# A clamp that reads PSUM, weight remainders on GpSimd, and a reordered beginning in a fused retention, mixer and MLP kernel

## The diff under test

Three things. First, the subtraction in `reduce_angle` writes its result back into the PSUM bank of the angles, and the clamp reads it there and writes `turn`; TensorE reuses the bank after the clamp and no longer after the subtraction. Second, the six `token_low` of the chunk loop run on GpSimd, each at the start of its turn of the loop, and `carry_state` moves one place later there. Third, the beginning: VectorE computes the two `theta_low` ahead of `finish_x(1)`, TensorE makes `theta(0)` in two halves with `scores(2)` between them and `keys_values(2)` behind, `turn_x(0)` moves forward, and five small filling matmuls stand where there were four in two places.

```diff
             def decay_keys(g):
                 pool.wait_ge(chunk_in[g % NQ], 16 * (g // NQ + 1))
+                if g == 2:
+                    pool.wait_ge(theta_lo, 2)
...
+            def token_low(p, third):
+                at = slice(third * THIRD, (third + 1) * THIRD)
+                pool.wait_ge(tok_hi, 3 * (1 - p) + third + 1)
+                pool.tensor_tensor(tw[:, p % 2, 1, at], raw[:, W_RAW[p], at], f32(tw[:, p % 2, 0, at]),
+                                   ALU.subtract).then_inc(tok_lo, 1)
...
             decay_keys(0)
             decay_keys(1)
+            carry_state(1)
             for g in range(NG):
-                if g + 1 < NG:
-                    carry_state(g + 1)
+                if 3 <= g < 9:
+                    token_low(1 - (g - 3) // 3, (g - 3) % 3)
+                if 2 <= g and g + 2 < NG:
+                    decay_keys(g + 2)
+                x_low(g)
                 if g < 2:
-                    x_low(g)
+                    decay_keys(g + 2)
                 if g + 2 < NG:
-                    decay_keys(g + 2)
-                if g >= 2:
-                    x_low(g)
+                    carry_state(g + 2)
...
-                dve.scalar_tensor_tensor(out=t, in0=fold[:, g % 2, :], scalar=-ROUND, in1=bank(BK_THETA + g % 2),
+                turns = bank(BK_THETA + g % 2)
+                dve.scalar_tensor_tensor(out=turns, in0=fold[:, g % 2, :], scalar=-ROUND, in1=turns,
                                          op0=ALU.add, op1=ALU.subtract).then_inc(frac_ready, 1)
                 dve.wait_ge(frac_ready, g + 1)
-                dve.tensor_scalar(t, t, 0.5, -0.5, ALU.min, ALU.max).then_inc(angle_ready, 1)
+                dve.tensor_scalar(t, turns, 0.5, -0.5, ALU.min, ALU.max).then_inc(angle_ready, 1)
...
-            for g in range(NG + 2):
-                if 0 <= g - 2:
-                    reduce_angle(g - 2)
-                if g < 2:
-                    finish_x(g)
-                if g == 1:
-                    for i in range(2):
-                        theta_low(i)
+            finish_x(0)
+            weigh(1)
+            advance_inner(1)
+            advance_outer(1)
+            for i in range(2):
+                theta_low(i)
+            finish_x(1)
+            weigh(2)
+            advance_inner(2)
+            advance_outer(2)
+            for g in range(2, NG + 2):
+                reduce_angle(g - 2)
...
-                if 3 <= g < 9:
-                    token_low(1 - (g - 3) // 3, (g - 3) % 3)
...
-                    pe.wait_ge(prob_ready, g)
+                    pe.wait_ge(prob_ready, g + 1 if g == 2 else g)
...
-            def theta(g):
+            def theta(g, ks=range(NK)):
...
                 if g >= 2:
-                    pe.wait_ge(frac_ready, g - 1)
+                    pe.wait_ge(angle_ready, g - 1)
-                for k in range(NK):
+                for k in ks:
...
             keys_values(0)
+            keep_warm(2, P)
             carried_in(0, False)
-            keep_warm(2, P)
             carried_in(0, True)
             scores(1)
             keys_values(1)
             inside(1)
             carried_in(1, False)
-            keep_warm(1, P)
+            turn_x(0)
             carried_in(1, True)
-            keep_warm(3, P)
-            theta(0)
+            keep_warm(5, P)
+            theta(0, range(0, 2))
+            scores(2)
+            theta(0, range(2, NK))
             keys_values(2)
-            scores(2)
-            turn_x(0)
```

More of the change, by code:

```diff
@@ L899, in token_low @@
                 at = slice(third * THIRD, (third + 1) * THIRD)
-                dve.wait_ge(tok_hi, 3 * (p if p > 1 else 1 - p) + third + 1)
+                dve.wait_ge(tok_hi, 3 * p + third + 1)
                 dve.tensor_tensor(tw[:, p % 2, 1, at], raw[:, W_RAW[p], at], f32(tw[:, p % 2, 0, at]),
@@ L1014, in _ @@
             dve.wait_ge(decay_in, 16)
-            for g in range(NG + 2):
-                if 0 <= g - 2:
-                    reduce_angle(g - 2)
-                if g < 2:
-                    finish_x(g)
-                if g == 1:
-                    for i in range(2):
-                        theta_low(i)
+            finish_x(0)
[10 more added lines that the diff above has]
+                reduce_angle(g - 2)
                 if g + 1 < NG:
                     weigh(g + 1)
-                if 2 <= g < NG:
+                if g < NG:
                     finish_x(g)
@@ L1031, in _ @@
                     z_low(g - (NG - 1))
-                if g >= 2:
-                    turn_parts(g - 2)
-                if 3 <= g < 9:
-                    token_low(1 - (g - 3) // 3, (g - 3) % 3)
+                turn_parts(g - 2)
             for tau in range(1, STEPS):
@@ L1371, in theta @@
                                lambda r: w_sq[:, r, k * DM:(k + 1) * DM], k == 0, k == NK - 1)
-                mm.then_inc(theta_ready, 1)
+                if ks[-1] == NK - 1:
+                    mm.then_inc(theta_ready, 1)
             def mix(s, js=range(QB)):
```

## The program it belongs to

```python
for t in range(S):
    state = gamma[None, :, None, None] * state + np.einsum('bhd,bhe->bhde', k[:, :, t], v[:, :, t])
    y[:, :, t] = scale * np.einsum('bhd,bhde->bhe', q[:, :, t], state)
...
theta = x @ w_theta
zr, zi = x * np.cos(theta), x * np.sin(theta)
y = np.einsum('ts,bsd->btd', w_tok_r, zr) + np.einsum('ts,bsd->btd', w_tok_i, zi)
u = x + y
x = u + np.maximum(u @ w_ch, 0.0)
...
xt = x.transpose(0, 2, 1)
h = np.maximum(xt @ w_tok1, 0.0) @ w_tok2
u = x + h.transpose(0, 2, 1)
return u + np.maximum(u @ w_ch1, 0.0) @ w_ch2
```

## Where the time went without the edit

| what | value |
|---|---|
| profiled execution, span | 423.37 us, 421.6 us |
| TensorE busy, share of the span | 409.2 us, 97% |
| VectorE busy | 299.9 us, 71% |
| ScalarE busy | 179.4 us, 43% |
| GpSimd busy | 136.6 us, 32% |
| granted TensorE clock | 1.00 |
| TensorE and VectorE busy, 0 to 10 us | 8.00, 2.72 us |
| TensorE and VectorE busy, 10 to 20 us | 7.33, 5.85 us |
| TensorE and VectorE busy, 40 to 60 us | 19.43, 19.43 us |
| TensorE and VectorE busy, 95 to 421.6 us | 323.73, 226.75 us |
| starts of theta(2), theta(7), theta(8), theta(11) | 31.85, 59.44, 65.88, 80.98 us |
| `decay_keys` on GpSimd, one | 1.04 us |
| `finish_x` on VectorE (reads PSUM, 128x512), one | 0.68 us |

### Profiler output for the unedited kernel

One profiled execution on the slowest core, in us unless ns is written; L12 is line 12 of the kernel. 1 busy time (PEld: TensorE's weight loads), 2 busy tenths in 40 slices (PEclk: granted clock), 3 DMA queues, 4 the chain that ended last, 5 costly groups with the idle time before them and its releaser, 6 DMA issues.

```text
span 421.6 us, 8664 instructions
## 1 busy us (share of the span) xinstructions
PE 409.2 (97%) x3610; PEld 390.9 (93%) x3610; DVE 299.9 (71%) x428; ACT 179.4 (43%) x273; POOL 136.6 (32%) x123
## 2 busy tenths in 40 slices
PE   8789989999999999999999999999999999999997
PEld 5568867799999999999989999999999999999996
DVE  2569999789999997234433995666446899999941
ACT  1336646844355456211221367134336733355500
POOL 2635556310220003999270008199350100000000
PEclk9999999999999999999999999999999999999999
DMA  8937652963396112001110330001022975520121
GB/s 303 404 137 281 243 202 114 192 123 124 114 189 196 52 51 84 18 0 51 50 47 4 151 149 1 2 2 50 0 76 90 342 171 130 95 75 20 56 84 67
DMA packets 12485, 47.84 MB, mean 113 GB/s; under 512 B 1184, under 2 KB 3360, under 8 KB 10656
## 3 DMA queue, kind: packets, MB, share of 16 engines
q1 hardware_dynamic: 9488, 33.03, 21.0%
q0 software_dynamic: 2816, 14.16, 14.9%
q10 hardware_dynamic: 144, 0.11, 0.1%
HBM read 41.00 MB, written 6.29 MB: 112 GB/s over the span
## 4 chain that ended last, share of the span: by engine, by line
PE 87%; DVE 5%; issue 4%; ACT 4%; POOL 0%; ACTq 0%
PE ps L1265 80%; PE ps L1271 1%; PE ps L1453 1%; DVE turn L947 1%; DVE turn L944 1%; ACT fold L701 1%; ACT tw L678 1%; ACT turn L707 1%; PE ps L1320 1%; PE ps L1284 1%; PE ps L1302 1%; ACT x_hi L688 1%; DVE w_sq L895 1%; PE ps L1343 1%; PE ps L1358 1%
## 5 line engine op out<-in xcount | busy, mean ns | idle before, releaser
L1265 PE MATMUL ps<-tw,zs 128*128 128x384 f32 x504 | 88.1, 335 | 0.0
L1265 PEld LDWEIGHTS ps<-tw,zs 128*128 128x128 f32 x504 | 87.4, 188 | 0.1
L1265 PE MATMUL ps<-h_ops_c,w_even 128*128 128x384 f32 x288 | 50.6, 334 | 0.0
L1265 PEld LDWEIGHTS ps<-h_ops_c,w_even 128*128 128x128 f32 x288 | 50.0, 188 | 0.0
L1265 PE MATMUL ps<-u_a,w 128*128 128x384 f32 x210 | 39.9, 334 | 0.0
L1265 PE MATMUL ps<-u_b,w 128*128 128x384 f32 x210 | 39.9, 334 | 0.0
L715 ACT ACTIVATE zs<-z 128x768 fp32r<-128x768 f32 x28 | 23.7, 845 | 35.0 <-PE ps L1265 35.0
L1265 PEld LDWEIGHTS ps<-u_a,w 128*128 128x128 f32 x210 | 36.7, 188 | 0.0
L1265 PEld LDWEIGHTS ps<-u_b,w 128*128 128x128 f32 x210 | 36.7, 188 | 0.0
L1265 PE MATMUL ps<-ut,w_sq 128*128 128x384 f32 x192 | 35.5, 338 | 0.0
L1265 PE MATMUL ps<-w_sq,x_hi 128*128 128x512 f32 x96 | 31.1, 404 | 2.3 <-DVE w_sq L895 1.4
(11 more groups left out here) (143 smaller groups left out, 781.0 us busy)
## 6 DMA issues: line engine op xcount, KB each, us to landing
qkv_in<-qkv SPq DMA_DIRECT2D x11, 1024.0 KB, 5.9
raw<-tok POOLq DMA_DIRECT2D x7, 1152.0 KB, 8.9
stage<-weights SPq DMA_DIRECT2D x11, 512.0 KB, 3.3
w_raw<-ch POOLq DMA_DIRECT2D x6, 768.0 KB, 7.7
cols_out<-res SPq DMA_DIRECT2D x2, 1536.0 KB, 5.5
total<-cols_out SPq DMA_DIRECT2D x4, 768.0 KB, 10.1
cols_out<-total SPq DMA_DIRECT2D x16, 192.0 KB, 1.8
raw<-tok SPq DMA_DIRECT2D x6, 384.0 KB, 6.8
```

Source lines behind the costliest of these rows:

```text
L1265: mm = pe.matmul(dst, left(l), right(r), start=first and n == 0, stop=last and n == 2, skip_group_check=True)
```

## Expected

The prediction took VectorE to be full late in the loop before, and the delayed x_low path to set the pace after. Terms +3.7 - 1.7 - 0.5 = +1.5, taken as +1.1, gave 426.2 us, range 422.0 to 428.8.

## On the chip

Change in run time: +1.3%.

| kernel | median us | lowest to highest | runs |
|---|---|---|---|
| before | 425.21 | 424.14 to 426.11 | 4 |
| changed | 430.23 | 428.54 to 432.56 | 4 |

The ratio is 1.013, 95% interval 1.0099 to 1.0162: the change makes the kernel 5.0 us slower. The profiled execution took 428.54 us with a span of 426.4 us, 4.8 us more than the span before.

The account below looks back on a forecast made before the run.

Parts of the forecast that it names:

- The latency from angle product g-2 to g becomes 9.5 us, with the product 12.5 for two chunks: Chunk loop: weight copy, remainder and decay_keys ahead of x_low stretch the wait between angle products to 9.5 us, 12.5 with product.
- 6.3 us a chunk: Loop from product 2 to 8: 6.3 us a chunk against 5.7 before, so product 8 ends 3.7 us later.
- Without remainders on VectorE TensorE's 5.6 us bound, worth 2 to 3 us: Late loop: VectorE falls to about 4.9 us a chunk, TensorE's 5.6 would bound; alone worth 2 to 3 us.
- The beginning gives back 1.7 us: Beginning: theta's weight remainders no longer wait behind finish_x(1) and half a product runs earlier, a gain of 1.7 us.
- The clamp saves nothing on average: VectorE's clamp in the loop: reading PSUM priced at 0.68 us against 0.72 on average before, so no saving.
- After chunk 8 TensorE recovers 0.5 us: Behind chunk 8: TensorE wins back 0.5 us or so of the loss.
- Taken as +1.1: Whole time: the sum of +1.5 us lowered to +1.1, since VectorE's relief may help where no cost was counted.

## Afterwards

### Why the time went up by 5.0 us and not by 1.1

The direction was right, but by another path than the one forecast; the range of 422.0 to 428.8 us did not hold 430.2. The main cause of the loss is GpSimd's order: the weight remainder, which waits for ScalarE's copy of the weights, ahead of `decay_keys` closes a loop of one chunk (keys_values, scores, weigh, finish_x, x_high, weight copy, weight remainder, decay_keys) that takes 6.88 us, where TensorE alone would need about 5.37. With these two operations exchanged, and no work removed, the changed kernel went from 430.2 to 423.3 us; with the remainder last on GpSimd it took 419.0 us, 1.4% faster than before.

- "The latency from angle product g-2 to g becomes 9.5 us, with the product 12.5 for two chunks": this path (waves, x_high, weight copy, remainder, decay_keys, x_low) exists and was sized well. With the keys ahead of the remainder, products waited for x_low every second time, 11.5 us for two chunks; the 1.04 us of decay_keys put back make 12.6. But it was not the longest path: in the changed kernel's trace an x_low ended 0.55 us before its product started.
- The step that failed is "6.3 us a chunk", priced at 3.7 us up to product 8 (its own 12.5 us for two chunks give 37.5 against 34.0 us, so 3.5). decay_keys was counted only as something that delays x_low. It was not asked who waits for decay_keys itself, now that it stands behind the wait for ScalarE's copy. Two turns of that ring take 13.8 us, more than 12.6. So products 2 to 8 lost 8.0 us and not 3.7: this term carries 4.3 us of the error. The trace shows it as TensorE waiting six times for the keys, 8.5 us in total. The kernel before with nothing but the move showed the same 6.88 us a chunk, at 432.6 us.
- "Without remainders on VectorE TensorE's 5.6 us bound, worth 2 to 3 us": right in kind, hidden by the loop. VectorE fell to 4.63 us of each chunk (forecast 4.9), and with the remainder last on GpSimd TensorE bound, at 5.37 us and not 5.6; the kernel before already ran its first chunks at 5.26 to 5.39. The worth was overrated: with the new clamp and the new beginning, remainders last on GpSimd took 419.0 us and remainders on VectorE 420.7, so 1.6 us; with the old clamp the two took 423.7 us both.
- "The beginning gives back 1.7 us": in the changed kernel's trace product 2 came 2.4 us earlier. Alone the beginning gained 1.7 us (ratio 0.9959), though more than half of its executions showed a granted clock below 1.0 on average; with the remainder last on GpSimd the old beginning cost 3.7 us, of which the traces place 1.9 up to product 2.
- "The clamp saves nothing on average": right for the whole time alone (ratio 0.9998, 0.9972 to 1.0024) and in the changed kernel (430.8 with the old clamp). But the average of 0.72 us mixes 0.43 us for a clamp by itself with 1.13 to 1.21 us beside `decay_keys`, and the slow ones fell into the late chunks that VectorE bounds: with the clamp alone changed, the products there started 5.97 us apart in place of 6.2 to 6.4. Beside GpSimd's remainder a clamp in SBUF took 2.05 us and not 0.69, and with the remainder last on GpSimd the old clamp cost 4.7 us (423.7 against 419.0). With the remainders on VectorE and the new beginning it cost 3.1 us (423.7 against 420.7), 2.0 of them between products 2 and 8 in the traces.
- "After chunk 8 TensorE recovers 0.5 us": 0.8 measured. "Taken as +1.1": the cut from the sum of +1.5 had no row behind it.

The measured terms, -2.4, +8.0 and -0.8, add up to the 4.8 us between the spans of the two profiled executions.

### What to carry to other kernels

When an operation with a wait is put at the head of an engine's turn, list all that stands behind it and ask for each who waits for it, not only for the one that was on the critical path before: follow each of them round until it comes back to the wait, and compare the rings by their time per chunk. Work that nobody needs soon belongs last in the turn; here that alone was worth 11 us (430.2 to 419.0). And a change that measures as nothing alone can be what makes another one pay: judge the clamp and the move together, not one by one. An average duration hides such a thing: ask in which chunks an operation is slow, and whether its engine sets the pace there.

### What the runs showed of the hardware that was not expected

A VectorE tensor_scalar from SBUF to SBUF that began 0.08 us after a GpSimd tensor_tensor of 1.84 us took 2.05 us in place of 0.43; the same clamp reading PSUM took 0.69 us beside the same GpSimd work. GpSimd is held in turn: its `decay_keys`, 1.04 us by itself, took 1.23 us when it began 0.33 us before the end of such a clamp in SBUF.

TensorE's clock fell in some executions, to the lower of its two levels (2.4 and 1.2 GHz), soon behind a stretch without matmuls. In the changed kernel with the old clamp, TensorE had waited 2.15 us for the keys; the next windows, and 64x64 matmul groups of 1.14 us in place of 0.69:

```profile
50.00:52.00 2.00, 0.00 (x0) 0.00 (x0) 1.04 (x2) 0.86 (x2) 2.00 (x3) 1.00 0.44 178
52.00:54.00 2.00, 1.97 (x68) 1.97 (x70) 0.00 (x0) 1.01 (x2) 1.78 (x2) 0.52 0.03 8
54.00:56.00 2.00, 2.00 (x18) 1.80 (x14) 1.88 (x4) 0.59 (x2) 0.00 (x0) 0.63 0.28 33
```

```profile
52.03 1.14 PE L1313 MATMUL ps<-qkv_in,k_dec 64*64 64x64 f32 x32 [2.15 <-POOL k_dec L576]
```

In the kernel with the remainder last on GpSimd and the last chunk's x_high ahead of the waves, the same followed an idle stretch of 1.75 us in the beginning (windows from 12 to 18 us):

```profile
12.00:14.00 2.00, 0.26 (x17) 0.12 (x7) 1.84 (x3) 1.54 (x2) 1.00 (x1) 1.00 0.99 414
14.00:16.00 2.00, 1.99 (x43) 1.47 (x42) 1.21 (x2) 0.00 (x0) 0.29 (x1) 0.70 1.01 426
16.00:18.00 2.00, 2.00 (x13) 2.00 (x10) 0.69 (x1) 0.63 (x1) 1.76 (x3) 0.50 0.89 320
```

There theta(0) started at 18.15 us, against 16.4 us in the same kernel without the x_high move. Not every such stretch was followed by a fall: one of 2.01 us at 33.3 us in the changed kernel was not, nor one of 2.21 us at 65.3 us in the first of these two kernels. The clock goes with part of the scatter between runs of one kernel: the changed kernel took 428.5 us at a mean granted clock of 1.0 and 432.6 us at 0.984, while the kernel with the remainder last on GpSimd, whose six runs all had 1.0, stayed within 1 us.
